# An MLP chain's second MLP in another order at its two ends

### Which function is being tuned?

```python
x = attention(q, k, v, M_prev, z_prev, beta)     # 2304 x 512
h = x @ w1_in; y = (h * sigmoid(h)) @ w1_out      # 512 -> 2048 -> 512
h = y @ w2_in                                     # 512 -> 1024
e = exp(h - max(h)); solu = h * e / (sum(e) + 1e-9)
ln = (solu - mean(solu)) / sqrt(var(solu) + 1e-6) * g_ln
out = ln @ w2_out                                 # 1024 -> 512
```

### What does the change do?

EARLY becomes 29: tile 0's hidden2 stands behind unit 28 on TensorE, softmax(0) and front(0) one unit earlier on ScalarE and VectorE. The three waits move from ahead of the second MLP's loop into turn_ln(0). product and ln_high and ln_low can be made in halves; front is cut in three parts, maximum, middle and moments. The loops of TensorE, with tiles 2 to 13, and of ScalarE lose their last pass. The last tiles are written out in this order:
- TensorE: both halves of hidden2(17) ahead of the first half of product(15); then turn_ln(16), the second half of product(15), product(16), turn_ln(17), product(17).
- ScalarE: softmax(16), first half of ln_high(16), softmax(17), second half of ln_high(16) once product(15) is done, result(15), ln_high(17), result(16), result(17).
- VectorE: maximum(17) ahead of ln_low(16), middle(17) between its halves, moments(17) behind it.

```diff
-EARLY = 30
+EARLY = 29
...
-            def ln_high(n):
-                for i in range(2):
+            def ln_high(n, halves=(0, 1)):
+                for i in halves:
...
-            with act.Fori(1, NTILE // 2 - 1) as i:
+            with act.Fori(1, NTILE // 2 - 2) as i:
                 tile2(2 * i + 1, 1, i)
                 tile2(2 * i + 2, 0, i)
-            tile2(NTILE - 1, 1, NTILE // 2 - 1)
-            result(NTILE - 1, 1, NTILE // 2 - 1)
+            n = NTILE - 1
+            tile2(n - 2, 1, n // 2 - 1)
+            softmax(n - 1, 0)
+            ln_high(n - 1, (0,))
+            softmax(n, 1)
+
+            act.wait_ge(o_done, n - 1)
+            ln_high(n - 1, (1,))
+            result(n - 2, 1, n // 2 - 1)
+            ln_high(n)
+            result(n - 1, 0, n // 2)
+            result(n, 1, n // 2)
...
-            tile2(NTILE - 2, 0, ahead=False)
-            tile2(NTILE - 1, 1, ahead=False)
+            n = NTILE - 1
+            front(n - 1, 0, False)
+            scale_ln(n - 1, 0)
+            maximum(n, 1, False)
+            ln_low(n - 1, (0,))
+            middle(n, 1)
+            ln_low(n - 1, (1,))
+            moments(n, 1)
+            scale_ln(n, 1)
+            ln_low(n)
...
             def turn_ln(n, par, first=False):
                 pe.wait_ge(ln_done, n + 1)
-                if not first:
+                if first:
+
+                    pe.wait_ge(y_first, firsts(BALL - 1))
+                    pe.wait_ge(y_added, adds(BALL - 1))
+                    pe.wait_ge(w2o_split, NF2)
+                else:
                     pe.wait_ge(lnt_split, 2 * n)
...
+            def product(n, par, parts=(0, 1)):
+
+                for part in parts:
+                    if part == 0 and (not isinstance(n, int) or n >= 2):
+                        pe.wait_ge(o_out, n - 1)
+                    pe.wait_ge(lnt_split, 2 * n + part + 1)
+                    for j in range(4 * part, 4 * part + 4):
...
-            pe.wait_ge(y_first, firsts(BALL - 1))
-            pe.wait_ge(y_added, adds(BALL - 1))
-            pe.wait_ge(w2o_split, NF2)
...
-            with pe.Fori(1, NTILE // 2 - 1) as i:
+            with pe.Fori(1, NTILE // 2 - 2) as i:
                 tile2(2 * i, 0)
                 tile2(2 * i + 1, 1)
-            tile2(NTILE - 2, 0)
-            tile2(NTILE - 1, 1, last=True)
+            n = NTILE - 1
+            tile2(n - 3, 0)
+            hidden2(n - 1, 0, 0)
+            turn_ln(n - 2, 1)
+            hidden2(n - 1, 0, 1)
+            hidden2(n, 1, 0)
+            hidden2(n, 1, 1)
+            product(n - 2, 1, (0,))
+            turn_ln(n - 1, 0)
+            product(n - 2, 1, (1,))
+            product(n - 1, 0)
+            turn_ln(n, 1)
+            product(n, 1)
```

More of the change, by code:

```diff
@@ L1072, in split_y, with maximum @@
                 dve.tensor_tensor(y_lo[:, par], src, y_hi[:, par].bitcast(F32), ALU.subtract).then_inc(y_split, 1)
-            def front(n, par, ahead):
+            def maximum(n, par, ahead):
                 if isinstance(n, int) and n == 0:
@@ L1081, in front, with middle @@
                     split_y(n + 2, par)
+            def middle(n, par):
+                h2 = banks[:, 2 * par:2 * par + 2]
                 dve.wait_ge(exp2, n + 1)
@@ L1085, in front, with moments @@
                 dve.tensor_scalar(st[:, par, 12:13], st[:, par, 3:4], 1e-9, None, ALU.add).then_inc(step2, 1)
+            def moments(n, par):
                 dve.wait_ge(u_done, n + 1)
@@ L1096, in front @@
                 dve.tensor_scalar(st[:, par, 7:8], st[:, par, 6:7], 1e-6, None, ALU.add).then_inc(step2, 1)
+            def front(n, par, ahead):
+                maximum(n, par, ahead)
+                middle(n, par)
+                moments(n, par)
             def scale_ln(n, par):
@@ L1127, in _, with ln_low @@
             dve.wait_ge(y_added, adds(BALL - 1))
-            def ln_low(n):
-                for i in range(2):
+            def ln_low(n, halves=(0, 1)):
+                for i in halves:
                     dve.wait_ge(lnt_hi_done, 2 * n + i + 1)
@@ L1133, in ln_low, with tile2 @@
                                       lnt_hi[:, 4 * i:4 * i + 4].bitcast(F32), ALU.subtract).then_inc(lnt_split, 1)
-            def tile2(n, par, ahead=True):
-                front(n, par, ahead)
+            def tile2(n, par):
+                front(n, par, True)
                 scale_ln(n, par)
@@ L1361, in turn_ln, with tile2 @@
                     mm.then_inc(ln_turned, 1)
[L1363 to L1373, removed]
-            pe.wait_ge(y_first, firsts(BALL - 1))
-            pe.wait_ge(y_added, adds(BALL - 1))
-            pe.wait_ge(w2o_split, NF2)
-            def tile2(n, par, start=False, first=False, last=False):
-                if not last:
-                    hidden2(n + 1, 1 - par, 0, start)
+            def product(n, par, parts=(0, 1)):
[4 more added lines that the diff above has]
+                    for j in range(4 * part, 4 * part + 4):
+                        for i, (a, w) in enumerate(((lnt_hi, w2_out_hi), (lnt_hi, w2_out_lo), (lnt_lo, w2_out_hi))):
+                            mm = pe.matmul(bank[6 + par], a[:, j], w[:, j], start=(j == 0 and i == 0),
+                                           stop=(j == NF2 - 1 and i == 2), skip_group_check=True)
+                    if part == 1:
+                        mm.then_inc(o_done, 1)
+            def tile2(n, par, start=False, first=False):
+                hidden2(n + 1, 1 - par, 0, start)
                 turn_ln(n, par, first)
-                if not last:
-                    hidden2(n + 1, 1 - par, 1, start)
+                hidden2(n + 1, 1 - par, 1, start)
                 product(n, par)
```

### What did one profiled run look like?

How to read it: one execution, slowest core, us unless ns; L and a number is a source line. 1 busy time by engine, 2 the same in 40 slices (tenths; PEclk the granted TensorE clock), 3 DMA queues, 4 the chain that set the end, 5 groups by cost and what they waited for, 6 DMA issues and landing times.

```text
span 905.6 us, 13741 instructions
## 1 busy us (share of the span) xinstructions
PE 858.3 (95%) x4736; PEld 749.9 (83%) x4736; DVE 548.7 (61%) x1216; ACT 422.5 (47%) x928; POOL 356.8 (39%) x367
## 2 busy tenths in 40 slices
PE   4788799999999999999999999999998999999996
PEld 3777688888888888888888879999997888888885
DVE  6888775887775566575565533144425666666663
ACT  4777657766655645556655434334111222222221
POOL 5777657767645446455555224133110000000000
PEclk9888889999999999999999999999998999999999
DMA  5222245666655444544444337434300000000000
GB/s 167 76 66 72 85 145 200 212 207 234 230 182 170 164 140 145 175 141 147 146 150 147 109 130 304 137 117 139 118 0 1 24 23 23 23 23 23 23 24 23
DMA packets 48042, 105.64 MB, mean 117 GB/s; under 512 B 7536, under 2 KB 18800, under 8 KB 47728
## 3 DMA queue, kind: packets, MB, share of 16 engines
q1 hardware_dynamic: 47984, 104.89, 34.6%
HBM read 83.37 MB, written 21.50 MB: 116 GB/s over the span
## 4 chain that ended last, share of the span: by engine, by line
PE 64%; issue 25%; DVE 5%; ACT 2%; POOL 1%; DMA 1%; SPq 1%; POOLq 0%; ACTq 0%
PE banks L1245 23%; PE banks L1257 20%; PE banks L1213 9%; PE banks L1165 7%; PE banks L1193 5%; DVE pt_lo L914 1%; DVE phi L881 1%; PE banks L1371 1%; DVE neg_max L901 1%; POOL st L645 1%; DVE xc_lo L932 1%; PE banks L1168 1%; DMA z_row<-in_z_prev 1%; ACT pt_hi L667 0%; DVE k_lo L876 0%
## 5 line engine op out<-in xcount | busy, mean ns | idle before, releaser
L1257 PE MATMUL banks<-g_hi,wr 128*128 128x512 f32 (+1 forms) x640 | 196.7, 375 | 1.1 <-POOL g_lo L546 0.8
L1245 PE MATMUL banks<-xc_hi,wr 128*128 128x512 f32 x384 | 133.7, 409 | 4.1 <-DVE xc_lo L932 4.1
L1257 PEld LDWEIGHTS banks<-g_hi,wr 128*128 128x128 f32 x640 | 118.6, 188 | 15.7 <-issue 1.6
L524 POOL TENSOR_SCALAR prob<-prob,inv_sum,gate_all 128x576 f32<-128x576 f32 (+2 forms) x144 | 97.8, 681 | 70.5 <-DVE inv_sum L908 68.1
L667 ACT ACTIVATE pt_hi<-banks 128x512 fp32r<-128x512 f32 (+2 forms) x160 | 77.7, 490 | 94.2 <-PE banks L1193 93.0
L1257 PE MATMUL banks<-g_lo,wr 128*128 128x512 f32 (+1 forms) x320 | 117.8, 368 | 0.0
L901 DVE TENSOR_REDUCE neg_max<-banks 128x1 f32<-128x576 f32 (+2 forms) x144 | 69.7, 484 | 66.7 <-PE banks L1168 66.0
L542 POOL TENSOR_TENSOR g_lo<-gu,g_hi 128x512 fp32r<-128x512 f32 x48 | 62.0, 1291 | 111.6 <-ACT g_hi L711 111.5
L914 DVE TENSOR_TENSOR pt_lo<-banks,pt_hi 128x512 fp32r<-128x512 f32 (+2 forms) x160 | 86.9, 547 | 17.0 <-ACT pt_hi L667 16.3
L645 POOL TENSOR_TENSOR st<-st 128x1 f32<-128x1 f32 x18 | 9.9, 549 | 218.5 <-DVE st L1096 218.5
L1213 PE MATMUL banks<-pt_hi,vm 128*128 128x320 f32 (+4 forms) x352 | 92.0, 292 | 2.0 <-issue 1.2
(11 more groups left out here) (110 smaller groups left out, 1910.9 us busy)
## 6 DMA issues: line engine op xcount, KB each, us to landing
wr<-split_w SPq DMA_DIRECT2D x96, 512.0 KB, 3.3
split_w<-wr SPq DMA_DIRECT2D x32, 512.0 KB, 4.4
q_raw<-in_q_t SPq DMA_DIRECT2D x16, 288.0 KB, 2.8
k_raw<-in_k_t SPq DMA_DIRECT2D x16, 288.0 KB, 3.2
qn_raw<-in_q_n SPq DMA_DIRECT2D x16, 288.0 KB, 3.5
out<-o SPq DMA_DIRECT2D x18, 256.0 KB, 2.0
vm_raw<-in_v_main SPq DMA_DIRECT2D x16, 256.0 KB, 2.6
wr_raw<-in_w_in SPq DMA_DIRECT2D x16, 256.0 KB, 4.3
```

The lines of the kernel that those rows point to most:

```text
L524: pool.tensor_scalar(pr, pr, inv_sum[p % 2][:, t:t + 1], gate_all[:, source(p), 1:2], ALU.mult, ALU.mult)\
L1245: mm = pe.matmul(out_bank, w[:, a, k], x[:, k], start=(i == 0), stop=(i == 3 * KC - 1))
L1257: mm = pe.matmul(out_bank, w[:, a, k], g, start=(i == 0), stop=(i == 11))
```

### How long did it take before?

| | us |
|---|---|
| median of three runs (904.7 to 907.11) | 905.37 |
| the profiled execution | 907.41 |
| its span, first to last instruction | 905.6 |
| TensorE busy in it | 858.3 |
| VectorE busy | 548.7 |
| ScalarE busy | 422.5 |
| GpSimd busy | 356.8 |

### Faster or slower?

Faster: a run takes 0.98% less time than it did.

| | before | changed |
|---|---|---|
| median, us (4 runs each) | 906.24 | 897.59 |
| lowest to highest | 904.7 to 908.65 | 896.67 to 898.33 |
| profiled execution | 907.41 | 897.43 |
| its span | 905.6 | 895.6 |

The ratio of the changed kernel to the one before is 0.9902, with a 95% interval of 0.9878 to 0.9926. A second comparison (5 runs against 16) gave 0.9885, 0.9857 to 0.9914. The two comparisons put the change at 1.0 and 1.15%, some 9 and 10.4 us; the prediction said 9.6 us and 895.8 us. The four runs of before are the three of the prediction and one more, 908.65.

A forecast was written before the change was run, and what follows sets the result against it. TensorE, busy 95% of the span, was taken as the bound, so only stops and low clock could be won. Head 5.9, tail 2.4 and clock 1.4, less 0.1, made 9.6: 905.4 to 895.8 us, range 893.9 to 898.9.

The forecast's parts named there:

- Head, after: Between the MLPs: tile 0's product begins at 690.4 instead of 696.29, 5.9 us gained, despite a new 0.57 us wait.
- The moved waits cost nothing: Before the first transposes: last additions end by 684.9, tile 1's first half at 686.8, so no stop; uncovered, 0.9 us.
- Middle: Loops over the middle tiles: one pass fewer, straight code instead, same instructions; change of zero.
- Tail, after: Last tiles: 2.3 us stop before tile 17's transposes vanishes, gaining 2.36; 1.1 stop stays; last product 5.7 for 7.09, gaining 1.4.
- Rival 1: Tail: tile 17's chain late or clock low at the last product, giving back 1.0 to 1.4 us: 897.0; chance 0.14.
- Rival 2: Head: clock falls at the new wait of unit 31, up to 4.8 us back: 898 to 900.6; chance 0.06.
- Rival 3: One end fails to do what it says: tail alone 901.7, head alone 899.5 us; chance 0.05.
- Rival 4: Loop exits or block edges: an engine stands for want of instructions, slower, 908.1 us with 12.3 of stops; chance 0.03.
- The low clock goes: Behind the old stops: full clock instead, gaining 2.5 and 0.4 us in the head, 1.4 at the last product.
- So I take them from the median: Base of the forecast: gains subtracted from the median, 905.4 - 9.6 = 895.8 us; from the profiled execution, 897.8.

The follow-up runs named there:

- chain_longer: Changed kernel with tile 17's two moments instructions issued twice, lengthening that tile's chain; ratio 0.9921 to before, tail 18.06 us.
- early_only: Kernel before with EARLY = 29 alone, waits and tail as before; ratio 0.9939 to before.
- head_only: Kernel before with EARLY = 29 and the three waits moved into tile 0's transposes, tail as before; ratio 0.9952 to before.
- clock_kept: Kernel before with useless matmuls filling two idle stretches of TensorE, between the MLPs and ahead of tile 17's transposes, no wait removed; ratio 0.9967 to before.
- before_b: Kernel before, unchanged, run once more for a second profile; head 32.26 us, tail 21.83 us.

### Why was the prediction right?

The time lay in the range, the sign and the size were right, and the mechanism was the forecast one at both ends. By its steps:
- *Head, after.* New wait before unit 31's second half: 0.57 predicted; between its start and the half unit before there are 0.57 more than the usual step (the profile lists 0.40, since it models the matmul's end). Gain 5.9 predicted, 5.83 in the first pair of profiles.
- *The moved waits cost nothing.* Right: no stop before the first transposes. The runs add what the prediction didn't say, that either head edit alone gives five of the six microseconds.
- *Middle.* A change of zero predicted: from tile 0's product to tile 16's transposes it is 185.00 us in both profiles (696.29 to 881.29, 690.15 to 875.15), in the changed one at clock 1.00.
- *Tail, after.* Transposes of tile 17 with no stop, then 1.1, then 5.7: all three as predicted. ScalarE's exponential behind the first copy and VectorE's moments behind the second subtraction stand in the trace as worked out, and chain_longer shows the absence of spare time. (The sum takes 0.1 off for a hop that the 2.36 holds already, which changes nothing.)
- *Rival 1* (tail late or clock low) didn't come: in five profiles with the new tail the clock read 1.00 over the last product. *Rival 2*: the clock held behind the stop of unit 31 in every profile that has it. *Rival 3*: each end alone did what it says. *Rival 4*: no stop at a loop's exit in any of TensorE's lists.

Two terms were less sound than they looked.
- *"The low clock goes" as a fixed 2.9 + 1.4 us.* The clock behind the old stops is drawn anew in each execution: in four profiles with the old head it cost 0 to 2.9 us (32.26, 33.88, 34.94 and 35.13, where 32.26 has none), and eight old tails took 19.41 to 22.29. Their means, 34.05 and 21.43, less 29.3 and 16.9 make 4.75 + 4.53 = 9.3 us. That the sum of one profile, 9.6, came so near is in part luck: a high draw in the head met a low one in the tail.
- *"So I take them from the median."* The profiled execution of before took 907.41, above the three runs and not the top one of them (907.11), and its sum gave 897.8; the changed kernel's profiled execution took 897.43, its median was 897.59. I took the sum from the median of the three runs instead, 905.37, on the low side of a wide spread: with the fourth run the median is 906.24, and 23 later runs have 906.85. Of the 1.8 us between 895.8 and 897.59 that base makes 0.9, and the other 0.9 is the gain, 8.65 in these medians for 9.6, a difference within the spread. So 897.59 lies outside the forecast's own bounds (gains of 8.7 to 10.6, 894.8 to 896.7), in the part of the range that was added for the runs' spread and the rivals.

### What carries over to other kernels?

When this pipeline of tiles ends, only the last tile's chain is uncovered; it is covered by giving the tail's matmuls another order, and how far that goes is found by walking every queue in turn, the one where the exponential or the moments wait behind other tiles' work above all. A wait belongs in front of the first instruction that needs it, and a stop that can't be closed is worth shortening, or filling even with useless matmuls (0.9967 of before, up to 0.9986, for the two stops of this kernel). Take the clock's part of a stop's price from several profiles, since one shows a single draw.

### What did the runs show of the hardware?

With the same stops, the granted clock fell or didn't: behind a stop of 3.4 us it averaged 0.90, 0.90, 0.95 and 1.00 over the head in four profiles, and behind 2.3 and 0.7 to 1.1 us, with eight transposes between, the last product ran at 0.64 to 1.00 in eight. When it fell differed too: in early_only and head_only the clock from the first of those transposes to the last product was 0.50, so it had fallen within the stop of 2.3 us already, and in clock_kept, with that stop filled down to 0.2, it was 1.00. No stop of 1.1 us or less, alone, was followed by a low clock in the stretches looked at here.

The totals' spread (903.3 to 909.71 in 23 runs of the kernel before) has more than one source. One lies ahead of the change: unit 28 starts between 658.88 and 663.12 us in the thirteen profiles that have their first stop there, with the same instructions ahead of it. Two others are the old head and the old tail, which differ by up to 2.9 us each: of the 3.1 us between the spans of before and before_b, 1.4 are in the start of unit 28 and 2.9 in the head, less 1.1 in the tail. In the changed kernel both stretches repeat within 0.03, and the 1.7 us between its two profiles' spans all lie ahead of unit 28. From 130 to 640 us the clock was 1.00 in every profile, over the first 130 us 0.84 to 0.89 in those thirteen, 0.84 in the two with the latest start. The page's clock row shows what differs, in the first six slices of the span. The kernel before, then the changed one:

```profile
PEclk9888889999999999999999999999998999999999
```

```profile
PEclk9889989999999999999999999999999999999999
```

Which stop there draws the low clock wasn't looked into.
